# Splitting the weights of experts 0 and 1 at other places in a retention and mixture-of-experts kernel

**Profile.** The page is one execution under the profiler, slowest core; times in us unless marked ns, Lnnn a source line. Parts: engine busy times, 40 slices in busy tenths (PEclk is TensorE's granted clock), DMA queues, the critical chain, the costliest instruction groups (busy, mean ns, idle before and its releaser), DMA issues.

```text
span 275.3 us, 5367 instructions
## 1 busy us (share of the span) xinstructions
PE 250.9 (91%) x2109; PEld 215.9 (78%) x2109; DVE 169.6 (62%) x361; ACT 107.4 (39%) x176; POOL 78.5 (29%) x70
## 2 busy tenths in 40 slices
PE   8699699497879988999999999999999999999990
PEld 3488588385769677898798799789879879989970
DVE  0445775876569996864857567477395665746311
ACT  2122335024246504562644626345264363544100
POOL 3564128245334640240024024021311402102111
PEclk9999979899789999999999999999999999999997
DMA  6999839943194582897194665836828547300010
GB/s 227 397 413 402 324 118 270 415 162 120 33 341 194 150 307 68 336 311 265 62 338 155 244 215 172 358 107 240 314 82 335 190 199 227 141 2 38 10 40 7
DMA packets 16666, 57.34 MB, mean 208 GB/s; under 512 B 2511, under 2 KB 2767, under 8 KB 16640
## 3 DMA queue, kind: packets, MB, share of 16 engines
q1 hardware_dynamic: 13248, 47.24, 47.7%
q0 software_dynamic: 3392, 9.74, 9.7%
HBM read 51.56 MB, written 6.82 MB: 212 GB/s over the span
## 4 chain that ended last, share of the span: by engine, by line
PE 74%; DVE 10%; DMA 5%; issue 4%; ACT 2%; POOL 1%; SPq 1%; POOLq 0%; DVEq 0%; ACTq 0%
PE ps L1194 27%; PE ps L1223 26%; PE ps L1062 5%; DVE w_lo L650 4%; DMA qkv_sb<-qkv 3%; PE ps L1099 3%; PE ps L1074 2%; PE ps L1173 2%; PE ps L1051 2%; PE ps L1190 2%; DMA x_sorted<-x_rows_sb,slot 2%; PE ps L1219 1%; DVE h_summed L874 1%; PE ps L1084 1%; DVE expert_row L695 1%
## 5 line engine op out<-in xcount | busy, mean ns | idle before, releaser
L650 DVE TENSOR_TENSOR w_lo<-w_raw,w_hi 128x1024 fp32r<-128x1024 f32 x64 | 80.0, 1261 | 16.8 <-ACT w_hi L524 16.8
L1194 PE MATMUL ps<-xT_split,w_hi 128*128 128x208 f32 (+3 forms) x448 | 75.3, 274 | 0.0
L1223 PE MATMUL ps<-w_hi,hT_split 128*128 128x512 f32 (+3 forms) x224 | 73.3, 397 | 0.1
L1194 PEld LDWEIGHTS ps<-xT_split,w_hi 128*128 128x128 f32 x448 | 68.4, 191 | 0.8
L524 ACT CAST w_hi<-w_raw 128x1024 fp32r<-128x1024 f32 x64 | 65.3, 1047 | 0.0
L1194 PE MATMUL ps<-xT_split,w_lo 128*128 128x208 f32 (+3 forms) x224 | 61.4, 274 | 0.0
L426 POOL DMA_INDIRECT out<-y_rows,scatter_idx x16 | 20.8, 1298 | 137.9 <-DVE y_rows L907 130.7
L1223 PEld LDWEIGHTS ps<-w_hi,hT_split 128*128 128x128 f32 (+3 forms) x224 | 39.8, 178 | 12.1 <-issue 0.8
L1223 PE MATMUL ps<-w_lo,hT_split 128*128 128x512 f32 (+3 forms) x112 | 44.1, 394 | 0.0
L1194 PEld LDWEIGHTS ps<-xT_split,w_lo 128*128 128x128 f32 x224 | 42.9, 191 | 0.0
L546 ACT ACTIVATE hT_split<-ps 128x416 fp32r<-128x416 f32 (+3 forms) x28 | 13.8, 493 | 37.3 <-PE ps L1194 37.3
(11 more groups left out here) (150 smaller groups left out, 285.2 us busy)
## 6 DMA issues: line engine op xcount, KB each, us to landing
w_raw<-w SPq DMA_DIRECT2D x64, 512.0 KB, 6.1
qkv_sb<-qkv SPq DMA_DIRECT2D x24, 512.0 KB, 7.0
c_attn_sb<-c_attn SPq DMA_DIRECT2D x1, 512.0 KB, 5.4
c_attn_sb<-c_attn SPq DMA_DIRECT2D x1, 292.0 KB, 6.5
out<-y_rows,scatter_idx POOLq DMA_INDIRECT x16, 3.2
x_sorted<-x_rows_sb,slot POOLq DMA_INDIRECT x12, 4.4
x_gathered<-x_sorted,gather_idx_sorted POOLq DMA_INDIRECT x12, 6.2
c_route_sb<-c_route SPq DMA_DIRECT2D x1, 185.0 KB, 9.5
```

The costliest lines, as they stand in the source:

```text
L650: V.tensor_tensor(w_lo[s % 2][:, half, at], raw[s % 2][:, half, at], w_hi[s % 2][:, half, at].bitcast(fp32), ALU.subtract).then_inc(w_rdy, 1)
L1194: last = MM(h_ps(u, i)[:, b, 0:n], w[par][:, 0, cols_], xs[:, u % 2, k, x, 0:n], start=(k == 0 and w is w_hi and x == 0), stop=(k == KD - ...
L1223: last = MM(d_banks[t][0:n, :], hT[:, k, x, at], w[par][:, 1, cols_], start=(k == 0 and w is w_hi and x == 0), stop=(k == KF - 1 and x == 1))
```

**Starting point.**

| What | us |
|---|---|
| Median of 3 runs (279.89 to 281.08) | 280.45 |
| The profiled execution's own time | 277.5 |
| Its span in the trace | 275.3 |
| TensorE matmul (PE), busy | 250.9 |
| VectorE (DVE), busy | 169.6 |
| ScalarE (ACT), busy | 107.4 |
| GpSimd (POOL), busy | 78.5 |

**Computes.**

```python
def _attn_ref(q, k, v):
    ...
    for t in range(S):
        state = gamma[None, :, None, None] * state + np.einsum('bhd,bhe->bhde', k[:, :, t], v[:, :, t])
        y[:, :, t] = scale * np.einsum('bhd,bhde->bhe', q[:, :, t], state)

def _moe_ref(x, w_gate, w_local, w1, w2):
    ...
            fresh_e = int(np.argmax(logits[b, s]))
            if s == 0 or local_gate[b, s] < 0.5:
                e = fresh_e
            else:
                e = prev_e if prev_e >= 0 else fresh_e
            prev_e = e
            ...
            h = np.maximum(x[b, s] @ w1[e], 0.0)
            out[b, s] = p[e] * (h @ w2[e])
```

**Change tried.** It moves instructions in five places. (1) ScalarE makes the high parts of expert 0's first four pieces one chunk earlier, and VectorE subtracts the low parts at the end of a chunk, not at its start. (2) ScalarE's copy of the logits is a function of its own, and near the end of attention it and the exponentials stand ahead of the copy of the rows; in `route_a` the wait for the last group's exponentials stands later. (3) All eight loads of expert 1's weights wait for the gather of unit 1's tile; before, only the last four did. (4) The split of expert 1's first four pieces moves from unit 0 into unit 1, one piece behind each hidden part. (5) The routing steps that are woven into `up(0)` stand at later products.

```diff
--- before.py
+++ after.py
@@ -340,10 +340,9 @@
                 load_piece(0, 1, p, slice(0, 1))
 
             sp.wait_ge(y_done, NX)
+            sp.wait_ge(xr_done, NX)
+            sp.wait_ge(xg_in[1], 16)
             for half in range(2):
-                if half == 1:
-                    sp.wait_ge(xr_done, NX)
-                    sp.wait_ge(xg_in[1], 16)
                 for p in range(PIECES):
                     load_piece(1, half, p, slice(1, 2))
             sp.wait_ge(dm, DMETA["experts"])
@@ -483,10 +482,12 @@
 
         @block.scalar
         def _(act):
-            def rows_out(m):
+            def logits_out(m):
                 act.wait_ge(xr_done, m + 1)
                 nc.scalar.copy(lgp[:, m % RING, :, :].rearrange("p (a m) e -> p a m e", a=2),
                                xl_ps[:, :, :, P:XL]).then_inc(l_ready, 1)
+
+            def rows_out(m):
                 if m >= RING:
                     act.wait_ge(x_out[m % RING], 16 * (m // RING))
                 nc.scalar.copy(xr[:, m % RING, 0:DM].rearrange("p (a m w) -> p a m w", a=2, m=2),
@@ -561,19 +562,21 @@
             nc.scalar.copy(idw[:, :, P:XL], idr[:, P:].rearrange("p (n e) -> p n e", n=HP)).then_inc(idw_ready, 1)
             for m in range(NX):
                 if m > 0:
+                    logits_out(m - 1)
                     rows_out(m - 1)
                 for g, ms in enumerate(GROUPS):
                     if ms[-1] + 2 == m:
                         keep_row(g)
                         exps(g)
-                if m in SPLIT_AT:
-                    w_high(0, 0, SPLIT_AT.index(m))
                 y_transposed(m)
+                if m + 1 in SPLIT_AT:
+                    w_high(0, 0, SPLIT_AT.index(m + 1))
             g = len(GROUPS) - 2
             x_high(0, 0)
             keep_row(g)
+            logits_out(NX - 1)
+            exps(g)
             rows_out(NX - 1)
-            exps(g)
             w_high(0, 1, 0)
             keep_row(g + 1)
             exps(g + 1)
@@ -583,14 +586,12 @@
             w_high(0, 1, 3)
             for p in range(1, PIECES):
                 h_high(0, p)
-                w_high(1, 0, p - 1)
-            w_high(1, 0, PIECES - 1)
             for t in range(len(UNITS[1][1])):
                 x_high(1, t)
             for u in range(1, NU):
                 for i in range(4):
                     h_high(u, i)
-                    if u >= 2 and u < NE:
+                    if u < NE:
                         w_high(u, 0, i)
                 if u + 1 < NU:
                     x_high(u + 1, 0)
@@ -657,7 +658,6 @@
                 dve.wait_ge(l_ready, ms[-1] + 1)
                 if g > 0:
                     dve.wait_ge(pr, (g - 1) * RP + PR["codes"])
-                    dve.wait_ge(ex_ready, g)
                 k.did(V.tensor_reduce(lg[:, 0:n, :], lgp[:, s0:s0 + n, :, :].rearrange("p g n e -> p g e n"),
                                       AX.X, ALU.add))
                 k.wait(1)
@@ -673,6 +673,8 @@
                 k.wait(4)
                 k.did(V.tensor_tensor(cand[:, 0:n, :], eq[:, 0:n, :],
                                       less8.unsqueeze(1).to_broadcast([P, n, NE]), ALU.mult))
+                if g > 0:
+                    dve.wait_ge(ex_ready, g)
                 k.did(V.tensor_tensor(lm[:, 0:n, :], lg[:, 0:n, 0:NE],
                                       mx[:, 0:n].unsqueeze(2).to_broadcast([P, n, NE]), ALU.subtract))
                 k.wait(6)
@@ -922,8 +924,6 @@
                     V.tensor_copy(tri[:, :], tri_f)
                     V.tensor_copy(base_b[:, :], base_row)
                     V.tensor_copy(ident_b[:, :], ident).then_inc(init, 1)
-                if m in SPLIT_AT:
-                    w_low(0, 0, SPLIT_AT.index(m))
                 if m % NC < NC - 1:
                     state(m)
                 for g, ms in enumerate(GROUPS):
@@ -937,6 +937,8 @@
                         if g == FIRST_PART:
                             first_part()
                         route_d(g)
+                if m in SPLIT_AT:
+                    w_low(0, 0, SPLIT_AT.index(m))
             g = len(GROUPS) - 2
             tile_meta(0, 0)
             x_low(0, 0)
@@ -961,15 +963,11 @@
             h_low(0, 3)
             w_low(0, 1, 3)
             sort_a()
-            w_low(1, 0, 0)
-            w_low(1, 0, 1)
             tile_meta(1, 0)
             x_low(1, 0)
             y_rows(0, 0)
             sort_b()
             over_a()
-            w_low(1, 0, 2)
-            w_low(1, 0, 3)
             for u in range(1, NU):
                 if u == 1:
                     h_sum(u, 0)
@@ -1269,7 +1267,7 @@
             def last_rank():
                 rank(g + 1)
                 totals()
-            up(0, {(0, 1): rank_before_last, (0, 3): last_codes, (2, 1): last_cols, (2, 3): last_rank})
+            up(0, {(0, 2): rank_before_last, (1, 1): last_codes, (2, 3): last_cols, (3, 2): last_rank})
             down(0, 0)
             x_transpose(1, 0)
             sorted_places()
```

**Estimate beforehand.** It took TensorE's idling for VectorE, mostly for the expert-row scan, as the limit where the change acts. 7 us up to the first transpose plus 1.4 us later make 8.4 us, the rest unchanged: 272 us, range 267.5 to 276.5 us.

**Outcome.** Faster: a run takes 4.1% less time than it did.

The changed kernel took 268.15 us (median of 4 runs, 267.76 to 272.72) against 280.17 us before (4 runs, 276.88 to 281.08), with a ratio of 0.9592 and a 95% interval of 0.95 to 0.9684. In a second comparison, made with the experiments, it took 270.73 us (4 runs, 269.35 to 270.80) against 277.82 us (13 runs, 274.69 to 281.69): 0.978, interval 0.9677 to 0.9883. Both say faster; they differ in how much, 12.0 us and 7.1 us by the medians, 4.1% and 2.2% by the ratios.

A forecast was written before the change was run, and what follows sets the result against it.

The forecast's parts named there:

- About 8 of the 10.3 us of waits for the scan go: Attention chunks: high part a chunk earlier and subtraction behind the scan remove about 8 of TensorE's 10.3 us of waits.
- 2 us are given back: Attention chunks: the subtraction, now ahead of the next chunk's masking, costs about 2 us.
- The clock returns some 2 us: Around two idle stretches, granted clock 0.84 (46 to 56 us) and 0.81 (65 to 74 us): less idling returns some 2 us.
- 7 us up to the first gathered tile's transpose: Start to that transpose (74.31 us before): 7 us gained, the last split chunk's gain largely lost waiting for the gather.
- 1.4 us in the second tile's unit: Expert 0's second tile: moving expert 1's two subtractions (2.34 us) takes 1.4 us off, where TensorE waited 1.7 us.
- The way to a slower kernel: Expert 1's weights arrive late, holding up second tile and expert 1 by over 10 us: about 283 us; chance of slower 0.04.

**Why the prediction was right.**

It said 272 us, 8.4 us less than before, and faster, with a range of 267.5 to 276.5 us; 268.15 us and 270.73 us were measured, 12.0 us and 7.1 us less by the medians of their comparisons. The main cause is the one it put first: TensorE stood idle for the expert-row scan (VectorE's step that gives each row its expert), and the scan stood behind the split of a weight piece, for whose high part VectorE waited and whose low part it then subtracted. With that part of the change alone (high parts a chunk sooner, low parts at the end of the chunk) the kernel took 270.0 us against 277.8 us, a ratio of 0.9778 (0.9676 to 0.9879), as much off as with everything (270.7 us, 0.978); TensorE's waits for the scan fell from 10.3 us to 4.1 us. With expert 1's loads and split moved alone it took 277.75 us, a ratio of 1.0021 (0.9964 to 1.0078).

Term by term, in a trace of the changed kernel whose span was 6.7 us shorter than that before:

- **About 8 of the 10.3 us of waits for the scan go.** Right mechanism, too large: 5.5 us went in the whole change, 6.2 us with its attention part alone. One of the four waits, of 0.8 us, stood behind no split and stayed as it was. What it missed besides is that a sooner chunk meets a scatter that has not landed. ScalarE's copy of the seventh chunk's rows waited 4.27 us for the buffer of the first chunk's rows, against 0.55 us before, and TensorE waited 3.2 us for the scan behind it. With nine row buffers in place of six the waits for the scan were 1.5 us in all; that kernel took 267.5 us, not distinguishable from the changed kernel's time.
- **2 us are given back, since the subtraction now stands ahead of the next chunk's masking.** Too much for the change as it is: behind that masking TensorE waited 0.35 us for the routing's one-hot rows, in one chunk, and not at all before. With nine row buffers the term reached its size, 2.5 us in one wait, as the subtraction then met GpSimd's work and lasted 3.92 us.
- **The clock returns some 2 us.** The size fits: over the whole span TensorE was busy 1.8 us less for as many products. But it came elsewhere too. The granted clock rose from 0.84 to 1.00 between 36 and 46 us, and fell from 0.84 to 0.66 between 46 and 56 us, behind the wait that was left. It rose from 0.57 to 1.00 between 80 and 84 us, and expert 0's first tile took 9.82 us in place of 11.76 us for the products with the first half of its weights (10.31 us with the attention part alone). The prediction had no term for that stretch.
- **7 us up to the first gathered tile's transpose, as the gather has a chain of its own.** 4.8 us in the changed kernel's trace, 6.1 us with the attention part alone, 7.4 us in the changed kernel with the old order of expert 1's loads, which is the same program up to that point: one execution of this stretch differs from the next by as much as 2.6 us. TensorE did wait for the gather in these three, 1.0 us to 1.3 us, a wait that it did not have before. The forecast's own terms do not add up to 7: 8 less 2 plus 2 is 8, and with most of the last split chunk's wait (2.84 us) lost, between 5 and 6 are left, which is nearer to what was measured.
- **1.4 us in the second tile's unit.** This failed: nothing was gained from the first product with the second half of expert 0's weights to the end, 186.3 us before and after. The low part was waited for 0.6 us less (1.7 us to 1.1 us), but the products with that second half now waited 0.6 us for split weights, and the two waits inside the second tile's unit, 1.1 us in sum, became one of 1.1 us.
- **The way to a slower kernel, weights of expert 1 that arrive late.** It did not come up: TensorE had no wait from 100 us on in the changed kernel, and with the old order of these loads the kernel took 268.6 us, not distinguishable from the new one.

So the cause was named rightly, and that the total was near is in part luck: up to the first tile's transpose and in the second tile 2.2 us and 1.4 us too much were forecast, and 1.9 us in between were left out. The 12.0 us of the first comparison go beyond the sum of its terms; why the two comparisons differ by so much stays open.

**What to carry to other kernels.**

On an engine whose order is fixed by the program, work that nothing waits for yet belongs behind the step that another engine waits for; here that alone, with the cast it needs a chunk sooner, was worth 7.8 us of 277.8 us by the medians, 1.2% to 3.2% by the interval. Then look at what the sooner step runs into: buffers that a DMA has still to empty, and engines that now work at the same time. The later loads and the second split, moved by themselves, gave nothing measurable, which only a run of each part alone showed.

**What the runs showed of the hardware.**

The subtraction on VectorE, which reads two operands from SBUF, lasted 1.2 us in most places, and 2.03, 2.26, 3.10, 3.92 or 5.83 us in some where GpSimd multiplied at the same time. These five all end 1.08 to 1.09 us after the end of a multiplication on GpSimd: of one, one, two, three and four of them in a row. In the kernel before, 31.04 + 2.03 = 33.07 us stands against the end of this instruction of GpSimd at 31.99 us:

```profile
30.95 1.04 POOL L384 TENSOR_TENSOR k_decayed<-qkv_sb,c_attn_sb 128x512 f32<-128x512 f32 x1 [3.18 <-PE ps L1099]
```

So, by these ends, VectorE did not run slowly; it stood until GpSimd was through, and the trace counts that as busy. The prediction had taken 2.03 us and 3.10 us for the length of the work. It can also go the other way. In chunks 4 and 5 of the changed kernel the subtraction kept its length (32.29 us, 1.19 us long; 36.34 us, 1.22 us long), and it was GpSimd whose multiplications, 1.04 us and 1.27 us elsewhere, grew:

```profile
31.95 2.44 POOL L383 TENSOR_TENSOR k_decayed<-qkv_sb,c_attn_sb 128x512 f32<-128x512 f32 x1 [3.18 <-PE ps L1097]
36.67 2.02 POOL L391 TENSOR_TENSOR q_decayed<-qkv_sb,c_attn_sb 128x512 f32<-128x512 f32 x1 [2.28 <-PE ps L1097]
```

The second of these stands ahead of the scatter that landed late, on GpSimd itself, so the moved subtraction cost that scatter some 0.75 us (an estimate, 2.02 less 1.27 us).

The Trainium skill, "SBUF — State Buffer", section "Who interferes with whom", says: "A DVE instruction with two SBUF inputs contends with a GpSimd instruction that reads SBUF". By the same section the order of issue decides which of the two is blocked. The traces agree that they contend and that either can be the one that stands. Which of them it was does not follow from the starts in the trace: the subtraction of 5.83 us starts at 41.11 us and the first of the four multiplications at 41.35 us, yet the subtraction stood; in chunk 4 above the multiplication starts first and stood. VectorE stood through four multiplications in a row there, but with expert 1's loads and split moved alone it came in after one (2.26 us), and the next one of GpSimd, right behind, took 2.02 us.

The indirect scatters landed between 2.7 us and 7.2 us after their issue in the changed kernel's trace. The late one was issued at 39.86 us, between the loads of attention inputs at 36.55 us and 40.27 us, while 281 GB/s moved (39.8 to 47 us); that it queued behind them is argued, not shown. The rate alone does not set it: before, the same scatter landed in 4.15 us while 313 GB/s moved (41.7 to 45.9 us).

A wait of TensorE of 3.2 us was followed by products at about half their speed (2.19 us for eight that take 1.21 us at the full level), with a granted clock of 0.66 from 46 to 56 us. After a wait of 2.56 us in the kernel before, the eight right behind it still took 1.21 us, and sixteen that began 2.7 us after its end took 1.98 us in place of 1.05 us. A long wait can thus cost more than its own length.
